# Order of GpSimd's, ScalarE's and VectorE's side work in a fused attention and mixture-of-experts kernel

## The chip, the cores and the metric

The kernel runs on one core of a Trainium2 chip. The metric is the device time of one execution in microseconds. Before the change it is 826.7 us, the median of three runs (825.55 to 826.89).

## The reference

Three parts follow each other. B = 2, H = 8, S = 768, D = 64, 16 clusters; 8 experts of 512 x 1024; 1536 tokens of 512 features.

```python
q_assign = argmax(q_n @ c_n)                 # nearest of 16 centroids, per head
k_assign = argmax(k_n @ c_n)
scores = where(q_assign == k_assign, q @ k.T / sqrt(D), -1e9)
x = softmax(scores) @ v                      # attention, 16 heads of 768 x 64
e = argmax(x @ w_gate)                       # one expert per token, gate = its probability
y = gate * (relu(x @ w1[e]) @ w2[e])
h = y @ w_in
out = (h * tanh(softplus(h))) @ w_out
```

## The kernel before

All products are made to nearly full float32 precision from parts: each operand is split in a rounded high part and the low rest, and two or three matmuls of such parts are added. So every weight and every q and k costs elementwise work ahead of TensorE: a high part (a copy) and a low part (original minus high).

The engines run independent streams, ordered by semaphores that are written out by hand. The stages:

1. Ramp (0 to 42 us). The centroids are normalised, head 0's and head 1's similarities are made (`similarities`, L1406), VectorE finds the nearest centroid of each row (`sim_add`, `sim_first`, `sim_least`, `sim_hot`, L929 to L951), TensorE makes a mask of it and then the row maxima of the masked scores (`maxima`, six pairs of matmuls per head, L1413; `row_maxima`, L966). From these `cap` (L974) makes a table that `cap_turn` (L1332) brings into q1. `keep_busy` (L1326) is filler: transposes of the identity that nobody reads.
2. Attention (to 315 us). `iteration(i)` on TensorE and the loop at L1100 on VectorE do scores, exponentials and products of head i, row maxima of head i+1 and similarities of head i+2. After every second head `turn_x` and `logits` make the router's logits of a group of 128 features. VectorE's line 955 (`cap_evict`) is the first of a head. In its order: `cap_evict`, `k_mask`, row maximum 0, `out_rows` (L982 den to L995 x), row maximum 1, `sim_add`, row maximum 2, `sim_first` (L938 comparison, L940 product), row maximum 3, `sim_least`, maxima 4 and 5, `cap`, `sim_hot`. GpSimd's loop at L597 makes, for m = 2 to 17, the split of head m (`split`, L542 to L545), the sums of v (`v_total`, L554 to L560), and from m = 7 to 14 one chunk of the first expert's weights (`first_weights`, L564 high, L567 low). SP loads q, k, v and the weights' staging slots (four) and moves parts of the split.
3. Router (315 to 335 us). The last head's logits are made first (`last_logits`), then `choose` picks the expert, a scan ranks the tokens, and TensorE turns the ranks into the table of tokens per slot (L1601). GpSimd gathers the rows of x from DRAM by that table (`take`, L615), after SP's store of the last x (`x_stored`). The gates follow (L1191 to L1197, L1607). The first gathered block is transposed (`turn_block`, L1621) and split by VectorE (`split_x`, L1214 and L1216).
4. Experts (335 to 538 us). Blocks of 128 tokens, a loop over blocks inside a loop over pairs of experts (`over_blocks`); each engine reads the first and the last block of an expert from a table in SBUF (`value_load` in `expert_blocks`). Two sets of weights alternate. ScalarE loads and copies the high part of a chunk (`high`, L757 and L817), GpSimd makes the low part (`low_chunk`, L626); the load into a staging slot waits until the low part that used it is done (`w_ready`). GpSimd issues 4 gathers ahead, then up to two after each chunk of expert 1 until `FETCHED` are out, then one per expert.
5. The last two layers (538 to 823 us).

## Time and profile before

| | |
|---|---|
| median of three runs | 826.7 us |
| the profiled execution | 826.0 us |
| its span | 823.2 us |
| mean granted TensorE clock | 0.995 |
| TensorE matmul busy | 795.1 us, 97% |
| VectorE busy | 589.1 us, 72% |
| GpSimd busy | 406.9 us, 49% |
| ScalarE busy | 339.3 us, 41% |

The span is the time from the first to the last record of the profiled execution; 2.8 us of its time lie around it. Busy is the share in which an engine has an instruction; matmuls are pipelined and their ends are modelled, so a busy TensorE can still lose time. A clock of 1.00 is 2.4 GHz, 0.50 is 1.2 GHz. A slice in the view of stretches gives the stretch and its length, then for PE, PEld, DVE, ACT and POOL the busy us and (instructions), then the granted clock, the DMA share and GB/s. In the names PE is TensorE, PEld its weight load, DVE VectorE, ACT ScalarE, POOL GpSimd, SP SyncE.

### The profile page before, as it was taken

How to read it: one execution, taken by the hardware profiler on the slowest of the kernel's cores; microseconds unless marked ns; L12 is line 12 of the kernel's file. 1: busy time of each engine (PE TensorE's matmuls, PEld its weight loads, DVE VectorE, ACT ScalarE, POOL GpSimd, SP SyncE). 2: the span in 40 equal slices, each digit the busy share in tenths (PEclk: the TensorE clock that was granted, in tenths of full speed). 3: DMA queues.
4: the chain of work that ended last, by engine and by line, in shares of the span. 5: the costliest groups of instructions: out<-in, count | busy, mean ns of one | idle time of the engine just before them, and what ended most of it. 6: DMA issues, size and time to landing. Idle time of an engine off the chain costs nothing. (4 is left out here: it accounts for less than half of the span.)

```text
span 823.2 us, 12236 instructions
## 1 busy us (share of the span) xinstructions
PE 795.1 (97%) x4186; PEld 648.8 (79%) x4187; DVE 589.1 (72%) x1059; ACT 339.3 (41%) x511; POOL 406.9 (49%) x300
## 2 busy tenths in 40 slices
PE   7999999999999999999999999989999999999996
PEld 7777776767767767787888888888998998998994
DVE  5676777787876758553544544569998888989884
ACT  3244433333333433124444323074654555554552
POOL 3453456555553001899999779165333322422422
PEclk9999999999999999999999999999999999999998
DMA  6523444333312031677888667370000000100100
GB/s 158 122 57 78 122 109 126 99 103 84 103 38 58 10 122 46 218 249 264 255 266 259 213 217 244 110 232 1 2 1 27 14 0 1 39 1 1 39 1 38
DMA packets 51567, 84.93 MB, mean 103 GB/s; under 512 B 17088, under 2 KB 23232, under 8 KB 51520
## 3 DMA queue, kind: packets, MB, share of 16 engines
q1 hardware_dynamic: 33184, 37.20, 15.8%
q10 hardware_dynamic: 15856, 39.00, 15.3%
q0 software_dynamic: 2480, 8.13, 2.8%
q8 instruction: 26, 0.43, 0.2%
q14 instruction: 21, 0.17, 0.1%
HBM read 60.51 MB, written 10.49 MB: 86 GB/s over the span
## 5 line engine op out<-in xcount | busy, mean ns | idle before, releaser
L626 POOL TENSOR_TENSOR w_lo<-stage,w_hi 128x1024 fp32r<-128x1024 f32 x72 | 171.7, 2416 | 60.5 <-ACT w_hi L817 31.9
L682 POOL TENSOR_TENSOR g_lo<-t_g,g_hi 128x384 fp32r<-128x384 f32 x64 | 69.7, 1090 | 178.4 <-ACT g_hi L856 178.4
L1359 PE MATMUL ps_o<-probs,v 128*65 128x384 f32 x384 | 139.8, 486 | 0.0
L817 ACT CAST w_hi<-stage 128x1024 fp32r<-128x1024 f32 x70 | 72.9, 1049 | 146.8 <-POOL w_lo L626 75.0
L748 ACT ACTIVATE probs<-ps_s 128x768 f32<-128x768 f32 x96 | 77.9, 811 | 128.4 <-PE ps_s L1348 128.4
L966 DVE TENSOR_REDUCE row_max<-ps_w 128x1 f32<-128x768 f32 x92 | 86.5, 953 | 34.2 <-PE ps_w L1413 33.9
L1708 PE MATMUL ps_in<-x_hi,w_hi 128*128 128x384 f32 x256 | 84.2, 337 | 1.7 <-ACT x_hi L845 1.7
L1708 PE MATMUL ps_in<-x_hi,w_lo 128*128 128x384 f32 x256 | 84.2, 336 | 0.0
L1708 PE MATMUL ps_in<-x_lo,w_hi 128*128 128x384 f32 x256 | 84.1, 336 | 0.0
L1359 PEld LDWEIGHTS ps_o<-probs,v 128*65 128x65 f32 x384 | 50.2, 137 | 38.7 <-issue 35.8
L1724 PE MATMUL ps_acc<-w_hi,g_hi 128*128 128x512 f32 x192 | 77.3, 402 | 2.2 <-ACT g_hi L856 1.1
L1726 PE MATMUL ps_acc<-w_lo,g_hi 128*128 128x512 f32 x192 | 75.5, 393 | 0.0
L874 ACT ACTIVATE t_seed<-t_w,two 128x384 f32<-128x384 f32 x64 | 39.5, 617 | 86.4 <-DVE t_w L1309 86.4
L542 POOL TENSOR_TENSOR k<-zkq,zeros 128x768 fp32r<-128x768 f32 x14 | 20.5, 1467 | 101.3 <-DVE q L955 101.2
L1345 PE MATMUL ps_s<-q,k 128*128 128x384 f32 x192 | 65.0, 420 | 1.1 <-ACT probs L748 0.7
L1269 DVE SCALAR_TENSOR_TENSOR t_err<-t_w,t_seed 128x384 f32<-128x384 f32 x64 | 58.0, 907 | 0.7 <-ACT t_seed L876 0.6
L1413 PE MATMUL ps_w<-k,q 80*128 80x384 f32 x184 | 51.5, 371 | 6.8 <-DVE row_max L966 6.5
L1658 PE MATMUL ps_y<-w_hi,ht_hi 128*128 128x512 f32 x128 | 53.5, 418 | 0.0
L1708 PEld LDWEIGHTS ps_in<-x_hi,w_hi 128*128 128x128 f32 x256 | 47.9, 188 | 4.4 <-POOL w_lo L626 1.9
L1735 PE MATMUL ps_acc<-w_hi,g_lo 128*128 128x512 f32 x180 | 50.8, 390 | 0.0
L1658 PE MATMUL ps_y<-w_lo,ht_hi 128*128 128x512 f32 x128 | 50.7, 396 | 0.0
L1658 PE MATMUL ps_y<-w_hi,ht_lo 128*128 128x512 f32 x128 | 50.7, 396 | 0.0
(253 smaller groups left out, 1696.8 us busy)
## 6 DMA issues: line engine op xcount, KB each, us to landing
stage<-in_moe_w_dram ACTq DMA_DIRECT2D x56, 512.0 KB, 4.3
zkq<-in_kq_dram SPq DMA_DIRECT2D x16, 384.0 KB, 3.4
q<-k SPq DMA_DIRECT2D x30, 192.0 KB, 3.4
x_in<-xb SPq DMA_DIRECT2D x17, 256.0 KB, 4.3
y_rows<-y_sb SPq DMA_DIRECT2D x16, 256.5 KB, 4.3
stage<-in_moe_w_dram SPq DMA_DIRECT2D x8, 512.0 KB, 4.7
stage<-in_moe_w_in_dram ACTq DMA_DIRECT2D x8, 512.0 KB, 4.8
stage<-in_moe_w_out_dram ACTq DMA_DIRECT2D x8, 512.0 KB, 4.6
```

Of the source, the lines that this page charges most:

```text
L626: nc.gpsimd.tensor_tensor(w_lo[par][:, c, :], stage[:, c % STAGES, :], w_hi[par][:, c, :].bitcast(F32), ALU.subtract).then_inc(w_ready, 1)
L682: nc.gpsimd.tensor_tensor(g_lo[s % GATES][:], t_g[:], g_hi[s % GATES][:].bitcast(F32), ALU.subtract).then_inc(g_ready, 1)
L748: nc.scalar.activation(probs[j % 2][:].rearrange("p (a c) -> p a c", a=2), ps_s[:, :, 0:HALF], ACT.Exp, scale=SCALE).then_inc(exp_done, 1)
L817: nc.scalar.copy(w_hi[par][:, c, :], stage[:, c % STAGES, :]).then_inc(w_hi_done, 1)
L966: nc.vector.tensor_reduce(row_max[:, j:j + 1], max_place(n, j)[:, :, 0:HALF], AX.XY, ALU.max).then_inc(max_taken, 1)
L1269: nc.vector.scalar_tensor_tensor(t_err[:], w[:], 2.0, seed[:], ALU.add, ALU.mult).then_inc(newton, 1)
L1345: nc.tensor.matmul(ps_s[:, a, 0:HALF], k0[b][:, kk], q0[b][:, qq], start=True, stop=False)
L1359: ins = nc.tensor.matmul(ps_o[0:D + 1, a, 0:HALF], v1[h % 3][:, j, 0:D + 1], probs[j % 2][:, a * HALF:(a + 1) * HALF], start=(j == 0), sto ...
L1658: ins = nc.tensor.matmul(ps_y[:], ht[:, c, :], ww, start=(c == 0 and ht is ht_hi and w is w_hi), stop=(c == FC - 1 and ht is ht_lo))
L1708: ins = nc.tensor.matmul(ps_in[s % 4][:, 0:NT], w[0][:, ch, col:col + P], xx[n % 2][:, c, :], start=(i == 0), stop=(i == 3 * KC - 1))
L1724: nc.tensor.matmul(ps_acc[a][:], g_hi[s % GATES][:, rows], w_hi[1][:, f // 2, cols], start=(f == 0), stop=False)
L1726: nc.tensor.matmul(ps_acc[a][:], g_hi[s % GATES][:, rows], w_lo[1][:, f // 2, cols], start=False, stop=False)
```

## The change

- GpSimd's `split(m)` waits for the one-hot tables of head m-2 instead of for the cap's copy of head m-3. `first_weights` waits, ahead of the high part, for x of the head before and, ahead of the low part, for the two tables of `sim_first`.
- In the ramp, head 1's similarities come ahead of the last pair of maxima instead of the fourth; fillers go from 4 to 2 per pair and from 24 to 14 behind them. ScalarE's preload of a table moves behind its five copies.
- In the router `last_rows` comes ahead of `choose`; `choose` has one comparison fewer; ScalarE writes the last head's x ahead of the exponentials; VectorE makes the low part of chunk 1 of expert 1; `split_x(1, 1)` moves ahead of the operations that end in `rows_ready`; `FETCHED` is 13 instead of 14; TensorE reads the end of expert 0 ahead of the gates' matmuls and runs experts 0 and 1 outside the loop over pairs; fillers go from 18 to 9 and from 6 to 4.

```diff
@@ split, first_weights (GpSimd)
-                    pool.wait_ge(cap_in, m - 2)
+                    pool.wait_ge(nat_m, m - 1)
...
             def first_weights(c):
+                head = c + 4
+                pool.wait_ge(x_ready, head)
                 pool.wait_ge(w0_loaded[c % STAGES], 16 * (c // STAGES + 1))
                 nc.gpsimd.tensor_tensor(w_hi[0][:, c, :], ...)
                 pool.wait_ge(w0_hi, c + 1)
+                pool.wait_ge(sim_chain, 4 * (head + 2) + 3)
                 nc.gpsimd.tensor_tensor(w_lo[0][:, c, :], ...)
@@ gathers and weights of expert 1 (GpSimd)
-            FETCHED = NTT + 2
+            FETCHED = NTT + 1
...
             fetch(4)
+            pool.wait_ge(w_ready, CHUNKS + 1)
+            pool.wait_ge(low_by_v, 1)
+            pool.sem_inc(w_ready, 1)
             for q in range(1, E + 1):
-                for c in range(1 if q == 1 else 0, CHUNKS):
+                for c in range(2 if q == 1 else 0, CHUNKS):
@@ ScalarE
-            nc.scalar.preload_act_table_set("natural_log_exp_and_others")
             act.wait_ge(kq_loaded[0], 16)
...
             nc.scalar.copy(k1[1][:], zkq[1][:]).then_inc(hi_first, 1)
+            nc.scalar.preload_act_table_set("natural_log_exp_and_others")
...
-            act.wait_ge(lg_shift, B)
-            nc.scalar.activation(lg_exp[:], lg_exp[:], ACT.Exp).then_inc(lg_exped, 1)
             act.wait_ge(norm_chain, 4 * NH)
             act.wait_ge(out_taken, NH)
             for t in range(T):
                 ins = nc.scalar.mul(x[:, (B - 1) * T + t, DM - D:DM], fix[:, t, :], rden[:, t:t + 1])
             ins.then_inc(x_ready, 1)
+            act.wait_ge(lg_shift, B)
+            nc.scalar.activation(lg_exp[:], lg_exp[:], ACT.Exp).then_inc(lg_exped, 1)
@@ choose (VectorE)
-                        nc.vector.tensor_tensor(lg_exp[:, bt, :], mine, last(lg_mx[:, bt], E), ALU.subtract
-                                                ).then_inc(lg_shift, 1)
-                        step(nc.vector.tensor_tensor(lg_eq[:], mine, last(lg_mx[:, bt], E), ALU.is_ge))
+                        step(nc.vector.tensor_tensor(lg_exp[:, bt, :], mine, last(lg_mx[:, bt], E), ALU.subtract))
                     elif part == 2:
-                        step(nc.vector.tensor_tensor(lg_id[:], lg_eq[:], mid(iota_e[:], T), ALU.mult))
+                        nc.vector.scalar_tensor_tensor(lg_id[:], lg_exp[:, bt, :], 0.0, mid(iota_e[:], T),
+                                                       ALU.is_ge, ALU.mult).then_inc(lg_shift, 1)
+                        dve.wait_ge(lg_shift, b + 1)
@@ router (VectorE)
             last_logits()
+            last_rows()
             choose(1, range(5))
...
-            last_rows()
             step(nc.vector.tensor_tensor(seen[:], seen[:], hot[:], ALU.subtract))
...
+            dve.wait_ge(w_hi_done, 2)
+            nc.vector.tensor_tensor(w_lo[1][:, 1, :], stage[:, 1, :], w_hi[1][:, 1, :].bitcast(F32),
+                                    ALU.subtract).then_inc(low_by_v, 1)
             nc.vector.memset(offs[:, 0:1], 0.0)
...
             step(nc.vector.tensor_tensor(begun[:], begun[:], mid(gap[:], COLS), ALU.mult))
+            split_x(1, 1)
             step(nc.vector.tensor_reduce(gap_min[:], begun[:], AX.X, ALU.min))
...
-            split_x(1, 1)
             dve.wait_ge(gate_full, 1)
@@ TensorE
                 for j in range(T):
-                    if j == 3:
+                    if j == T - 1:
                         similarities(1)
                     if j >= 3:
-                        keep_busy(4, ps_w[1][:, 1, :])
+                        keep_busy(2, ps_w[1][:, 1, :])
                         pe.wait_ge(max_taken, j - 2)
                     maxima(0, j)
-                keep_busy(24, ps_w[1][:, 1, :])
+                keep_busy(14, ps_w[1][:, 1, :])
...
-            keep_busy(18, ps_s[:, 1, :])
+            pe.wait_ge(table_ready, 1)
+            first_end = pe.value_load(table[0:1, 1:2], min_val=1, max_val=BLOCKS - 2)
+            keep_busy(9, ps_s[:, 1, :])
...
-            keep_busy(6, ps_s[:, 1, :])
+            keep_busy(4, ps_s[:, 1, :])
...
-            over_blocks(pe, block_pe)
+            with pe.Fori(0, first_end) as g:
+                block_pe(g, 0, 0)
+            expert_blocks(pe, block_pe, 1, 1, 0)
+            with pe.Fori(1, E // 2) as ep:
+                for par in range(2):
+                    expert_blocks(pe, block_pe, ep * 2 + par, par, ep)
```

## Rows read from the trace of the kernel before

**Rows 1.** Waits of TensorE, 28 to 300 us (us in total, times, longest)
```profile
PE ps_w L1413 <- DVE row_max L966: 6.5, 8, 1.2
```

**Rows 2.** Timeline of VectorE: start us, us, engine, line, operation, [idle before, releaser]
```profile
78.70 0.95 DVE L955 CAST q<-ps_w 16x768 fp32r<-16x768 f32 x1 [1.91 <-PE ps_w L1332]
95.60 0.95 DVE L955 CAST q<-ps_w 16x768 fp32r<-16x768 f32 x1 [1.26 <-PE ps_w L1332]
...
247.53 0.95 DVE L955 CAST q<-ps_w 16x768 fp32r<-16x768 f32 x1 [0.94 <-PE ps_w L1332]
266.55 0.95 DVE L955 CAST q<-ps_w 16x768 fp32r<-16x768 f32 x1 [1.93 <-PE ps_w L1332]
283.45 0.95 DVE L955 CAST q<-ps_w 16x768 fp32r<-16x768 f32 x1 [1.26 <-PE ps_w L1332]
```

**Rows 3.** Timeline, one head from 133.48 us, and line 938 without GpSimd
```profile
134.60 1.47 POOL L542 TENSOR_TENSOR k<-zkq,zeros 128x768 fp32r<-128x768 f32 x1 [6.95 <-DVE q L955]
...
143.00 0.96 DVE L966 TENSOR_REDUCE row_max<-ps_w 128x1 f32<-128x768 f32 x1 [0.59 <-PE ps_w L1413]
143.37 2.36 POOL L567 TENSOR_TENSOR w_lo<-stage,w_hi 128x1024 fp32r<-128x1024 f32 x1
143.88 2.07 DVE L938 TENSOR_TENSOR sim_eq<-sim,sim_mx 128x192 f32<-128x192 f32 x1
...
147.26 0.98 PE L1413 MATMUL ps_w<-k,q 80*128 80x384 f32 x4 [0.58 <-DVE row_max L966]
...
276.92 0.35 DVE L938 TENSOR_TENSOR sim_eq<-sim,sim_mx 128x192 f32<-128x192 f32 x1
```

**Rows 4.** Timeline of the ramp; then slices of 1 us with the granted clock
```profile
5.33 1.28 ACT L698 ACT_TABLE_LOAD   x1
...
10.66 0.32 ACT L732 COPY sim_lo<-ps_w 128x192 f32<-128x192 f32 x1
...
17.27 0.84 PE L1406 MATMUL ps_w<-cc,q 128*128 128x32 f32 x6 [0.84 <-POOL q L594]
17.51 0.95 DVE L966 TENSOR_REDUCE row_max<-ps_o 128x1 f32<-128x768 f32 x1
...
22.43 3.02 PE L1326 MATMUL ps_w<-ident 128*128 128x128 f32 x24
22.67 0.96 DVE L966 TENSOR_REDUCE row_max<-ps_o 128x1 f32<-128x768 f32 x1 [0.53 <-PE ps_o L1413]
23.94 0.26 DVE L974 SCALAR_TENSOR_TENSOR nat_v<-natm,row_cap 128x96 fp32r<-128x96 f32 x1
25.20 0.61 PE L1332 MATMUL ps_w<-ident_r,nat_v 128*16 128x128 f32 x6
...
19.00:20.00 1.00, 1.00 (x8) 0.97 (x7) 0.32 (x1) 0.14 (x1) 1.00 (x1) 0.74 0.38 135
...
22.00:23.00 1.00, 1.00 (x6) 0.90 (x6) 0.47 (x2) 0.00 (x0) 0.51 (x1) 0.55 1.06 254
```

**Rows 5.** Timeline of the router; third row: DMA issues, size, us to landing
```profile
308.83 1.22 DVE L1007 TENSOR_TENSOR x_w<-x,wxt 128x1024 f32<-128x1024 f32 x1
...
321.62 1.54 ACT L796 ACTIVATE x<-fix,rden 128x64 f32<-128x64 f32 x6 [1.79 <-DVE fix L1056]
...
x_rows<-x SPq DMA_DIRECT2D x1, 384.0 KB, 5.1
...
329.22 1.15 POOL L615 DMA_INDIRECT xb<-x_rows,slot_tok  x1 [11.68 <-DMA x_rows<-x]
329.23 0.43 DVE L1196 TENSOR_TENSOR gate_in<-in_slot,gate_hi 128x240 fp32r<-128x240 f32 x1
...
332.74 0.66 PE L1621 MATMUL ps_x<-ident,xb 128*128 128x128 f32 x4 [0.47 <-DMA xb<-x_rows,slot_tok]
...
334.96 0.49 PE L1633 MATMUL ps_h<-w_hi,xt_hi 128*128 128x512 f32 x1 [1.13 <-DVE xt_hi L1214]
```

**Rows 6.** Timeline of TensorE at its fourth block of the experts
```profile
374.19 1.20 PE L1633 MATMUL ps_h<-w_hi,xt_hi 128*128 128x512 f32 x4 [1.34 <-POOL w_lo L626]
```

More of the change, by code:

```diff
@@ L87, in build @@
         lg_exp = sb("lg_exp", [P, NTT, E])
-        lg_eq = sb("lg_eq", [P, T, E])
         lg_id = sb("lg_id", [P, T, E])
@@ L324, in build @@
         lane_done = sem("lane_done")
+        low_by_v = sem("low_by_v")
         tok_full = sem("tok_full")
@@ L1203, in _ @@
             step(nc.vector.tensor_tensor(begun[:], begun[:], mid(gap[:], COLS), ALU.mult))
-            step(nc.vector.tensor_reduce(gap_min[:], begun[:], AX.X, ALU.min))
-            step(nc.vector.tensor_tensor(row_f[:], gap_min[:], edges[:, 0:COLS], ALU.add))
-            nc.vector.tensor_scalar_min(slot_no[:], col_no[:], float(SLOTS - 1))
-            nc.vector.tensor_copy(slot_row[:], row_f[:])
-            step(nc.vector.tensor_scalar(is_early[:], row_f[:], float(TT * P), None, ALU.is_lt))
-            step(nc.vector.reduce_sum(early_f[:], is_early[:], AX.X))
-            nc.vector.tensor_scalar_max(early[:], early_f[:], float(E)).then_inc(rows_ready, 1)
             def split_psum(hi, lo, ps, chain_value, done):
@@ L1247, in _ @@
             split_x(1, 1)
+            step(nc.vector.tensor_reduce(gap_min[:], begun[:], AX.X, ALU.min))
+            step(nc.vector.tensor_tensor(row_f[:], gap_min[:], edges[:, 0:COLS], ALU.add))
+            nc.vector.tensor_scalar_min(slot_no[:], col_no[:], float(SLOTS - 1))
+            nc.vector.tensor_copy(slot_row[:], row_f[:])
+            step(nc.vector.tensor_scalar(is_early[:], row_f[:], float(TT * P), None, ALU.is_lt))
+            step(nc.vector.reduce_sum(early_f[:], is_early[:], AX.X))
+            nc.vector.tensor_scalar_max(early[:], early_f[:], float(E)).then_inc(rows_ready, 1)
             dve.wait_ge(gate_full, 1)
```

## The prediction

> **What bounds the kernel now.** First the page's busy times: TensorE is busy for 97% of the span, so time can be gained only where TensorE stands still, or where it does filler. The waits of TensorE say where: in the attention it waits 6.5 us for row maxima, in 8 places [rows 1]. The engine's own bookkeeping is modelled, so I take the loss from the pace of the heads. VectorE's line 955 runs once per head and shows it [rows 2]. Two undisturbed ordinary heads take 95.60 - 78.70 = 16.90 and 283.45 - 266.55 = 16.90 us, and an undisturbed head with a group of logits takes 266.55 - 247.53 = 19.02 us. The eight heads between 95.60 and 247.53 are four of each kind: 4 x 16.90 + 4 x 19.02 = 143.68 us would do, and they take 151.93. So 8.25 us are lost there, 1.03 per head.
>
> Those eight are the heads in which GpSimd also makes a chunk of the first expert's weights. The timeline of one shows the cause [rows 3]: GpSimd starts the low part of the chunk at 143.37 (2.36 us, to 145.73). VectorE starts the comparison of the similarities at 143.88 and it takes 2.07 us, ending when GpSimd ends. Without GpSimd the same comparison takes 0.35. Behind it stands row maximum 3, for which TensorE waits 0.58 before its next maxima. So GpSimd's instruction holds one of VectorE's that reads two operands in SBUF. The reduction from PSUM at 143.00, beside the end of the high part and the start of the low one, isn't held (0.96).
>
> **Weight parts (GpSimd).** The high part now waits until VectorE has written x, the low part until both similarity tables are made. Both conditions come in the same head, so nothing of the order changes. In the head shown x is written ahead of the similarities' sum, so the high part starts about when it does now; the tables end, without the stall, at 143.88 + 2 x 0.36 = 144.6. The low part then runs from about 144.7 to 147.1, over row maxima and one reduction, and is done before the cap. GpSimd idles 6.95 us ahead of a split (first row of [rows 3]), so 1.4 us of delay hold up nobody behind it; whoever waits for a low part is SP's load into the same staging slot, four chunks and so four heads later. What is late next: in two of the heads the router's small operations on 48 columns follow. One (lg_exp) can be held by the low part until it ends, some 0.9 us; the undisturbed head has 1.26 us of VectorE idle before its line 955 (last row of [rows 2]), so I price that at nothing. Value: -8.25. Bounds: 0 (the stall only moves) to -8.25.
>
> **Splits (GpSimd).** The wait on the cap's copy becomes a wait on the one-hot tables, at the end of the head before. The split starts some 2.5 us earlier (its idle ends with line 955's work), and its three instructions then end near 137.3 instead of 139.8. That shortens the stall of the small `den` operation, which GpSimd's split holds too. It is worth nothing: 16.90 stands at 78.70, with that stall, and at 266.55, without GpSimd. Queued behind the split are v's sums and the weights, all earlier. SP's copies of the split go out earlier too, and are needed a head later. Value 0.
>
> **Ramp.** Before, row maxima 0 to 2 run back to back to 18.46, and 3, 4 and 5 each wait for TensorE, because two groups of similarities (0.84 for the first) and filler stand ahead of matmul pair 3; the last maximum ends at 22.67 + 0.96 = 23.63 [rows 4]. The cap's table is ready at 24.20, but TensorE is in 24 filler transposes from 22.43, and its cap transposes start at 25.20, a full us late. Now pairs 3 and 4 don't wait for the similarities: maxima 3 and 4 end at 18.46 + 2 x 0.9 = 20.3. The granted clock is low from 19 to 23 (the first and last of four slices stand in [rows 4]: 0.74, then 0.50 twice, then 0.55; 0.50 is 1.2 GHz, 1.00 is 2.4). The similarities start near 18.1, when pair 4 is issued, and take some 1.5 to 19.6. A filler takes 3.02 / 24 = 0.13 us at the high clock and about 0.25 at the low one; two of them and pair 5 (some 1.0) give 21.1; maximum 5 ends at 22.05 and the table is ready at 22.6. The 14 fillers, nine of them at the low clock, end near 23.5. So the cap starts at 23.5 instead of 25.20: -1.7. If the clock stays at 2.4 GHz, all of this ends near 22.2: -3.0. The price is on ScalarE: its table load (1.28) moves from ahead of the five casts to behind them. The casts start up to 1.28 earlier, but one waits for its data near 6.25, so the load ends near 10.85; the copy that opens head 0's similarities starts at 10.66 now, and all after it shifts by 0.2. Value -1.5, bounds -2.8 and +0.2.
>
> **Router.** On VectorE `last_rows` (half a microsecond) moves ahead of `choose`, one short comparison goes, and the old place of `last_rows` is freed. Counts start 0.25 later, and `over` waits for them instead of for `last_rows`: 0 net. ScalarE's six multiplications start when `last_rows` ends, 319.6 instead of 321.62 [rows 5]; the store of x goes out 2 us earlier and lands at 326.3 instead of 323.18 + 5.1 = 328.3. The first gather starts at 329.22 [rows 5]. It also needs the token table, whose cast ends at 328.15. If the 0.9 us between landing and gather belong to the gather itself, it gains 0.15; if they belong to the store, 0.9. I take 0.3. Next, after the four transposes (332.74), VectorE's copy ends at 334.13, yet the first expert matmul starts at 334.96: 0.83 us in which TensorE's sequencer reads two registers. Now one is read earlier and the other is a constant, so those go, less some loop setup: -0.8. VectorE gets 1.22 us more (a low part of 1024 columns, estimated as the product of line 1007, also 1024 columns from SBUF [rows 5]), after the gate. What follows is moved behind the split of x, and had 2.92 us of idle behind it. So -1.1, bounds -1.9 and 0.
>
> The Trainium skill, in GPSIMD Engine Reference, Key points, says that GpSimd shares its SBUF interfaces with VectorE and contends with VectorE instructions that have two SBUF inputs. By that rule alone VectorE's new low part could be held by a gather beside it, up to 1.15 us, which makes 815.7 of the forecast. The row speaks against: `gate_in` with two SBUF inputs starts at 329.23 beside the gather of 329.22 and takes 0.43 [rows 5].
>
> **Fewer fillers at the router.** Between the token matmuls and the experts, 24 fillers become 13. In the ramp the clock fell behind a stretch of narrow matmuls with few fillers [rows 4]. The router's matmuls are narrow too (20 and 40 columns). If the clock falls there, the start of the experts runs at 1.2 GHz for a while as the ramp did, and loses up to what the four slices lost there: 0.26 + 0.50 + 0.50 + 0.45 = 1.7. Value +0.6, bounds 0 and +1.7.
>
> **Expert weights.** TensorE waits 1.34 us before its fourth block, at 374.19, for expert 2's low part [rows 6]. GpSimd has worked almost without a gap since the gathers began, at 4.75 us per chunk of expert 1 (2.36 and two gathers of 0.95 and some 0.3 of waits each). Chunk 1's low part (2.4) now comes from VectorE before GpSimd needs it, one gather (1.25) leaves this stretch, and the gathers start 0.3 earlier: expert 2's parts come 4 us earlier. TensorE arrives 1.1 earlier. So the wait goes whole: -1.4, bounds -1.6 and 0. The gather that is left out is issued later, for a block far from due.
>
> **Sum.** -8.25 - 1.5 - 1.1 + 0.6 - 1.4 = -11.65. The profiled execution took 826.0 (span 823.2 and 2.8 around it), so 814.35; the median of the three runs is 0.7 above it, and I forecast 814.6.
>
> **Rivals.**
> 1. The clock stays high in ramp and router, and the gather gains its 0.9: -8.25 - 2.8 - 1.9 - 1.5 = -14.5, about 811.9. For it: the router stage keeps the high level now, and the ramp's wide pairs come closer together. Against: the ramp's clock fell with more filler than it will have. Chance 0.12.
> 2. The stall moves to another VectorE instruction with two SBUF operands (x, or the router's) and half the attention's gain is given back: -7.5, about 819. For it: x takes 0.95 beside GpSimd. Against: the undisturbed pace doesn't feel `den`. Chance 0.09.
> 3. The clock costs its 1.7, and ramp and router gain half: 817. Against: nothing; two fillers fewer in a stretch that was already thin. Chance 0.12.
> 4. Slower: the low part, now beside row maxima 3 and 4, holds these as it held the comparison. Each head then loses 2.0 us on TensorE's path instead of 1.03: +7.75 instead of -8.25, 830.6. It decides from 1.5 us lost per head. Against: the row maximum at 143.00 in [rows 3], beside GpSimd's two parts. Chance 0.03.
>
> Forecast 0.64. The range 811.3 to 818.2 holds it, rivals 1 and 3, and part of 2. What this kernel's measurement can tell from no change is about 0.2%, 1.7 us: faster by more 0.95, within 0.02, slower 0.03.
>
> **What would show it.** Right: line 938 at 0.35 in all heads and the pace of line 955 at 16.90 and 19.02 throughout; the cap's first transposes near 23.5; first gather near 328.9 less the shift of the stages before; no wait for w_lo at the experts' fourth block. Wrong: a low clock in the first blocks of the experts; line 938 or another of VectorE's held for over a microsecond; a pace above 17.0 or 19.1.

## The result, and the profile after

The kernel after takes 816.75 us, the median of four runs (816.3 to 817.57), against 826.7 before (825.55 to 826.89). The ratio of the two is 0.9893, with a 95% interval of 0.9879 to 0.9908: faster by 1.1%. The forecast was 814.6, with a range of 811.3 to 818.2. So the sign and most of the gain came as worked out, and 2.15 us less than forecast.

The profiled execution took 816.3 us, its span is 814.5, so 1.8 us lie around it and not the 2.8 of before's. The sum must be compared span with span: forecast 814.35 - 2.8 = 811.55, measured 814.5, so 2.95 us are missing inside the span.

| | before | after |
|---|---|---|
| span | 823.2 us | 814.5 us |
| mean granted TensorE clock | 0.995 | 0.990 |
| TensorE matmul busy | 795.1 us, 97% | 795.7 us, 98% |
| VectorE busy | 589.1 us, 72% | 571.0 us, 70% |
| GpSimd busy | 406.9 us, 49% | 403.6 us, 50% |

**Ramp and attention.** The timeline of after has these rows (start us, us, engine, line, operation, and in brackets the idle time before and what ended it). Lines are numbered anew: 955 is now 961, and 1332 is 1342.

```profile
23.54 0.61 PE L1342 MATMUL ps_w<-ident_r,nat_v 128*16 128x128 f32 x6
...
41.14 0.95 DVE L961 CAST q<-ps_w 16x768 fp32r<-16x768 f32 x1 [0.48 <-PE ps_w L1342]
...
93.97 0.95 DVE L961 CAST q<-ps_w 16x768 fp32r<-16x768 f32 x1 [1.26 <-PE ps_w L1342]
...
237.67 0.95 DVE L961 CAST q<-ps_w 16x768 fp32r<-16x768 f32 x1 [0.93 <-PE ps_w L1342]
```

The cap's transposes start at 23.54 (25.20 before, forecast 23.5), and head 1's line 961 at 41.14 instead of 42.77: -1.63. The eight heads from 93.97 to 237.67 take 143.70 us where [rows 2] have 151.93: -8.23 of the -8.25 in the sum. The comparison of line 938, now 944, shows why. This is the view of one line over all 16 heads (minimum, median and maximum in ns):

```profile
L944 DVE TENSOR_TENSOR sim_eq<-sim,sim_mx x16: 346/348/358, 12.3 to 267.1; 128x192 f32<-128x192 f32 x16
```

No head has the 2.07 us of [rows 3] any more. But in the ramp the new order has put another of VectorE's operations beside GpSimd, the first small one of `cap`. These are the rows of after:

```profile
21.18 1.81 POOL L545 TENSOR_TENSOR q<-zkq,k 64x768 fp32r<-64x768 f32 x1
...
21.96 1.05 DVE L977 TENSOR_SCALAR row_cap<-row_max 128x6 f32<-128x6 f32 x1
```

And this is the row of before, with GpSimd idle beside it:

```profile
23.66 0.17 DVE L971 TENSOR_SCALAR row_cap<-row_max 128x6 f32<-128x6 f32 x1
```

The last row maximum ends 1.70 us sooner (21.93 instead of 23.63), but `row_cap` takes 1.05 and ends with GpSimd's split (23.01 and 22.99). So the cap's table is ready at 23.38 instead of 24.20, only 0.82 sooner, where the prediction had 22.6.

**Router and first block.** The timeline of after again, answering to [rows 5]:

```profile
308.22 0.16 DVE L1046 TENSOR_TENSOR den<-den,ps_s 128x6 f32<-128x6 f32 x1 [0.47 <-PE ps_s L1504]
...
309.73 1.54 ACT L800 ACTIVATE x<-fix,rden 128x64 f32<-128x64 f32 x6 [1.84 <-DVE fix L1062]
...
318.37 1.20 PE L1336 MATMUL ps_s<-ident 128*128 128x128 f32 x9 [0.34 <-issue]
...
318.54 1.15 POOL L618 DMA_INDIRECT xb<-x_rows,slot_tok  x1 [10.85 <-DVE slot_tok L1194]
...
319.97 1.22 DVE L1206 TENSOR_TENSOR w_lo<-stage,w_hi 128x1024 fp32r<-128x1024 f32 x1
319.99 2.01 POOL L618 DMA_INDIRECT xb<-x_rows,slot_tok  x1 [0.30 <-issue]
...
320.10 2.43 PE L1619 MATMUL ps_w<-gate_in,at_lane 128*128 128x40 f32 x12 [0.54 <-DVE gate_in L1203]
...
322.37 1.11 PE L1336 MATMUL ps_s<-ident 128*128 128x128 f32 x4
...
323.28 1.06 PE L1633 MATMUL ps_x<-ident,xb 128*128 128x128 f32 x4
...
325.19 2.08 PE L1645 MATMUL ps_h<-w_hi,xt_hi 128*128 128x512 f32 x4
...
327.89 0.18 DVE L1260 TENSOR_TENSOR slot_gate<-ps_w,slot_gate 128x20 f32<-128x20 f32 x1
...
329.05 0.39 PE L1655 MATMUL ps_h<-w_hi,xt_hi 128*128 128x512 f32 x1
...
330.16 0.69 DVE L1234 TENSOR_SCALAR h_sb<-ps_h 128x512 f32<-128x512 f32 x1 [2.09 <-PE ps_h L1645]
```

I count from the last `den` of the attention (318.08 before, 308.22 after), so that what the earlier stages gained drops out. The gather comes 10.32 us behind it instead of 11.14, and it is released by `slot_tok`, no longer by the landing of x: -0.82. Yet the transposes of the first block start at 323.28, 4.74 behind the gather instead of 3.52, and wait for nobody: TensorE itself is late, with its gates' matmuls at 2.43 us. From the transposes to the first expert matmul it is 1.91 instead of 2.22. So that matmul is 16.97 us behind `den` against 16.88, and the gather's gain is gone. Then the first block loses. Its first relu starts at 330.16, 4.97 us behind the matmul, where it was 338.07 - 334.96 = 3.11 (the matmul is in [rows 5]).

The granted clock is the first suspect. In this view a row is a stretch, the busy times of PE, PEld, DVE, ACT and POOL in it, the granted clock, and DMA share and GB/s:

```profile
320.00:321.00 1.00, 0.90 (x6) 0.90 (x6) 1.00 (x2) 0.00 (x0) 1.00 (x1) 0.74 0.43 70
...
327.00:328.00 1.00, 1.00 (x5) 0.81 (x4) 0.89 (x7) 0.63 (x1) 0.92 (x1) 0.84 1.03 385
```

The six slices between stand at 0.50, that is 1.2 GHz; before, the clock was 1.00 in the whole stage. Ahead of the fall TensorE had run short groups with gaps of 0.34 and 0.54 us between them, the nine fillers of 318.37 among them.

Low clock and VectorE's part in the first block's loss can be told apart by the second group of matmuls (L1655 in the rows of after). These are before's rows:

```profile
337.87 0.40 PE L1643 MATMUL ps_h<-w_hi,xt_hi 128*128 128x512 f32 x1
...
338.07 0.69 DVE L1232 TENSOR_SCALAR h_sb<-ps_h 128x512 f32<-128x512 f32 x1 [2.92 <-PE ps_h L1633]
```

Before, the second group starts 2.91 us behind the first expert matmul, in after 3.86: the low clock costs 0.95. The relu starts 0.20 behind the second group before, and 1.11 in after: here VectorE itself is late, by 0.91.

**Experts and last layers.** The third and fourth block's y, once more from the timeline of after:

```profile
364.90 0.75 DVE L1247 TENSOR_SCALAR y_sb<-ps_y,gate_now 128x512 f32<-128x512 f32 x1 [2.10 <-PE ps_y L1670]
...
377.45 0.75 DVE L1247 TENSOR_SCALAR y_sb<-ps_y,gate_now 128x512 f32<-128x512 f32 x1 [2.11 <-PE ps_y L1670]
...
610.94 1.28 DVE L1300 COPY x<-ps_acc 128x512 f32<-128x512 f32 x2
...
680.06 1.88 DVE L1300 COPY x<-ps_acc 128x512 f32<-128x512 f32 x3
```

The fourth y comes 12.55 us behind the third, the pace of all blocks; before it was 14.17, and the wait of [rows 6] is gone. The last two rows bring a surprise. The last layers have the same code, but from their first matmul (530.62) to the first x copy it is 80.32 us instead of 79.68, and to the next 69.12 instead of 68.71.

The span falls by 8.7: -1.63 (ramp), -8.23 (attention), +0.09 (router), +1.84 (first block), -1.62 (fourth block), -0.2 (other blocks), +1.07 (last layers).

### The profile page after: what moved, and what is told of

The parts are those of the page before. It is cut to its first block and busy times, and to the rows that moved or that the text cites. A ratio compares the mean times of both kernels' runs of the same rounds, so it can differ in the third digit from the quotient of the medians.

```text
span 814.5 us, 12189 instructions
## 1 busy us (share of the span) xinstructions
PE 795.7 (98%) x4159; PEld 650.5 (80%) x4160; DVE 571.0 (70%) x1058; ACT 339.4 (42%) x511; POOL 403.6 (50%) x299
## 5 line engine op out<-in xcount | busy, mean ns | idle before, releaser
L629 POOL TENSOR_TENSOR w_lo<-stage,w_hi 128x1024 fp32r<-128x1024 f32 x71 | 169.4, 2412 | 62.6 <-ACT w_hi L823 32.2
L1279 DVE SCALAR_TENSOR_TENSOR t_err<-t_w,t_seed 128x384 f32<-128x384 f32 x64 | 58.9, 921 | 0.7 <-ACT t_seed L882 0.6
```

Source lines behind the costliest of these rows:

```text
L629: nc.gpsimd.tensor_tensor(w_lo[par][:, c, :], stage[:, c % STAGES, :], w_hi[par][:, c, :].bitcast(F32), ALU.subtract).then_inc(w_ready, 1)
```

## The experiments

Each kernel was compared with the kernel before in the same session; ratios and their intervals are against it, and a ratio of 0.001 is 0.8 us. To compare where the time goes I use one table of distances in us, all of them differences of rows as above: from the last `den` to the first gather and to the first expert matmul, from there to the first y, from the third y to the fourth, and in the last layers to the first x copy and from it to the second. "Low" is the time at 1.2 GHz between 315 and 335 us, from slices of 1 us.

| kernel | to gather | to matmul | to first y | third to fourth y | last, first x | second x | low |
|---|---|---|---|---|---|---|---|
| before | 11.14 | 16.88 | 12.86 | 14.17 | 79.68 | 68.71 | 0 |
| after | 10.32 | 16.97 | 14.70 | 12.55 | 80.32 | 69.12 | 6.8 |
| e1_gp_waits | 11.18 | 16.95 | 12.87 | 13.90 | 79.69 | 68.67 | 3.4 |
| e2_low_wait | 11.19 | 16.92 | 12.83 | 16.17 | 79.69 | 68.69 | 0 |
| e3_ramp_pe | 11.18 | 17.01 | 12.87 | 14.26 | 79.72 | 68.69 | 3.4 |
| e7_peel | 11.27 | 17.21 | 12.86 | 14.19 | 79.71 | 68.67 | 3.4 |
| e9_store | 10.43 | 16.20 | 12.85 | 13.99 | 79.67 | 69.05 | 0 |
| e10_low_v | 11.18 | 17.10 | 12.85 | 12.56 | 79.83 | 68.70 | 0 |
| e4_fill | 10.30 | 17.21 | 15.45 | 12.54 | 80.34 | 69.14 | 3.4 |
| e5_rows_first | 10.32 | 16.45 | 14.23 | 12.53 | 80.28 | 68.74 | 6.8 |
| e6_no_low_v | 10.31 | 16.17 | 14.79 | 12.54 | 80.26 | 68.74 | 3.4 |
| e8_best | 10.32 | 17.03 | 13.68 | 12.53 | 80.30 | 69.38 | 6.8 |
| e12_lean | 10.32 | 16.59 | 14.10 | 12.91 | 80.30 | 68.76 | 6.8 |
| e11_last | 10.32 | 17.23 | 13.20 | 12.54 | 82.75 | 69.02 | 6.8 |

### GpSimd's waits alone

```diff
-                    pool.wait_ge(cap_in, m - 2)
+                    pool.wait_ge(nat_m, m - 1)
...
             def first_weights(c):
+                pool.wait_ge(x_ready, c + 4)
...
                 pool.wait_ge(w0_hi, c + 1)
+                pool.wait_ge(sim_chain, 4 * (c + 6) + 3)
```

> The kernel before with GpSimd's three new waits alone (splits behind VectorE's table, low weight parts behind VectorE's chain, high parts behind x). Theory: all of the attention stage's gain and nothing else comes from here: eight heads 151.93 -> 143.70, so -8.2 us, some 818.5. Rival (the stall is freed only together with the rest of the change, or the ramp and router give more than their rows show): less than -6 us, above 820.5.

> The kernel before with one of the three waits, the one that holds GpSimd's low weight part behind VectorE's two-operand instructions of the head. Theory: the 2.07 us multiply beside the 2.36 us weight part is the whole stall, so this wait alone gives the same -8.2 us, some 818.5. Rival (the splits and the high part held VectorE too): it gives clearly less than all three waits together, by 1 us or more.

With all three waits: 817.21 us, 0.9899 (0.9883 to 0.9915). With the last one alone: 817.54 us, 0.9904 (0.9889 to 0.9919). Line 956 of the kernel with the one wait:

```profile
94.45 0.95 DVE L956 CAST q<-ps_w 16x768 fp32r<-16x768 f32 x1 [1.26 <-PE ps_w L1333]
...
238.16 0.95 DVE L956 CAST q<-ps_w 16x768 fp32r<-16x768 f32 x1 [0.93 <-PE ps_w L1333]
```

That is 143.71 us for the eight heads, with three waits 143.73. So the whole gain of the attention hangs on one wait ahead of one GpSimd instruction, and the splits and the high part are worth nothing, as forecast. Of after's 9.95 us about 8 come from here.

### The ramp, TensorE's part alone

```diff
-                    if j == 3:
+                    if j == T - 1:
                         similarities(1)
...
-                        keep_busy(4, ps_w[1][:, 1, :])
+                        keep_busy(2, ps_w[1][:, 1, :])
...
-                keep_busy(24, ps_w[1][:, 1, :])
+                keep_busy(14, ps_w[1][:, 1, :])
```

> The kernel before with TensorE's part of the ramp alone: the similarities after the last transposes and fewer fillers (2 and 14), ScalarE's table load left where it was. Theory: the ramp's -1.63 us is TensorE's order, and the moved table load cost 0.46 us of it (the first low split 11.12 against 10.66), so this gives -2.1 us, some 824.6. Rival A: the table load is hidden, it gives -1.6 us. Rival B: the first head needs the similarities where they were, and it gives 0.

823.14 us, 0.9979 (0.9969 to 0.9989): 0.9 to 2.6 us, about 1.7. The interval holds the theory's 2.1 and rival A's 1.6. The profiles have to be compared with care, since the same ramp differs from execution to execution. The one-wait kernel has before's ramp, and its profile shows no low clock there:

```profile
24.03 0.61 PE L1333 MATMUL ps_w<-ident_r,nat_v 128*16 128x128 f32 x6
...
41.63 0.95 DVE L956 CAST q<-ps_w 16x768 fp32r<-16x768 f32 x1 [0.48 <-PE ps_w L1333]
```

Head 1 comes at 41.63 instead of 42.77 with nothing changed in the ramp. This experiment's profile has no low clock either and comes at 40.44, 1.19 sooner. But 0.49 of that is older than TensorE's new order: VectorE's first maximum of the similarities starts at 11.36 here and at 11.85 in the one-wait kernel. From there to head 1 it is 29.08 us here and 29.78 there, so at the high clock the new order brings 0.70. Part of what it gains is lost again to the held `row_cap`: TensorE waits 1.28 us for the cap's table here, and 1.29 in e6_no_low_v, whose ramp is that of after without a low clock.

Before and after have 3.4 us of low clock each in the ramp. Counted in the same way they take 42.77 - 11.40 = 31.37 us and 41.14 - 11.87 = 29.27: 2.10 for the order. The other 0.47 of the -1.63 is the later start, which is what this theory had put on the moved table load. The load is at least part of it. In after it ends at 11.11 and the copy that opens the similarities starts at 11.12; over seven profiles each, the first maximum starts at 11.30 to 11.85 with the load where it was (mean 11.50) and at 11.53 to 12.31 with it moved (mean 11.89). A single pair of profiles can't show these 0.4 us.

### More filler at the router

```diff
-            keep_busy(9, ps_s[:, 1, :])
+            keep_busy(18, ps_s[:, 1, :])
...
-            keep_busy(4, ps_s[:, 1, :])
+            keep_busy(6, ps_s[:, 1, :])
```

> The kernel after with the fillers of before at the router (18 and 6 in place of 9 and 4). Theory: the clock stays at 1.00 from 320 to 328 us, and the first expert block wins back what the 1.2 GHz there cost it: -0.5 to -1.5 us against after, some 815.5. Rival A: the fall comes from the last head's earlier end and not from the fillers, then the clock falls again and the time is that of after (816.7). Rival B: the clock stays high but the block was held by the late load of the next rows and VectorE's late entry: no gain, or a loss of up to 0.5 where the fillers stand ahead of the gate's transposes.

817.01 us, 0.9898 (0.9883 to 0.9914), no gain on after. The clock falls all the same, from 318 to 321, and is back before the first expert matmul at 324.94. And the first block is slower than ever, 15.45. Its rows on VectorE:

```profile
327.44 0.18 DVE L1260 TENSOR_TENSOR slot_gate<-ps_w,slot_gate 128x20 f32<-128x20 f32 x1
330.42 0.69 DVE L1234 TENSOR_SCALAR h_sb<-ps_h 128x512 f32<-128x512 f32 x1 [2.80 <-issue]
```

The idle time is put down to issue, that is, to nobody else. Between `slot_gate` and its first instruction in the loop over blocks VectorE needs 2.8 us (register reads and loop setup). This is rival B. It isn't always that long: in e6_no_low_v the same stretch is 2.08, also put down to issue. Before, it stood as 2.92 us "waiting for TensorE", from 335.15 to 338.07. That wait was real, as the relu follows the second group of matmuls by 0.20 in all kernels where VectorE is in time, but it covered the entry. So the slack was 0.1 to 0.8 us and not 2.92.

### Row numbers ahead of the split

```diff
             step(nc.vector.tensor_tensor(begun[:], begun[:], mid(gap[:], COLS), ALU.mult))
+            step(nc.vector.tensor_reduce(gap_min[:], begun[:], AX.X, ALU.min))
...
+            nc.vector.tensor_scalar_max(early[:], early_f[:], float(E)).then_inc(rows_ready, 1)
...
             split_x(1, 1)
-            step(nc.vector.tensor_reduce(gap_min[:], begun[:], AX.X, ALU.min))
...
-            nc.vector.tensor_scalar_max(early[:], early_f[:], float(E)).then_inc(rows_ready, 1)
```

> The kernel after with VectorE's seven operations on the row numbers back ahead of the split of the first x block (they end before that block is turned). Theory: VectorE enters the block loop late in after, because these operations stand between the split and the loop; the time from the first expert matmul to the first y falls from 14.70 us to the 12.86 us of before, so -1.8 us against after, some 815.0. Rival: the loss is the 1.2 GHz stretch; then the interval stays above 14 us where the clock falls, and the gain is under 0.5 us.

814.43 us, 0.9864 (0.985 to 0.9878), 2.4 us below after by the ratios, and the intervals don't meet. The profile shows 1.3 of it in its span, and doesn't bear out the theory's size. `slot_gate` now ends at 325.69 and VectorE waits in the loop, so the stretch of 2.8 is covered; the first y still comes 14.23 us behind the first matmul, since the clock is low until 328. Here the rival holds for 1.4 us. Late entry and low clock lie over each other: take the low clock away alone (e4_fill) and nothing is gained, take the late entry away alone and 0.5 is. The rest of this kernel's gain in the profile is 0.5 at the first matmul (16.45) and 0.4 in the last layers.

### Without VectorE's low part

```diff
-            FETCHED = NTT + 1
+            FETCHED = NTT + 2
...
-                for c in range(2 if q == 1 else 0, CHUNKS):
+                for c in range(1 if q == 1 else 0, CHUNKS):
...
-            nc.vector.tensor_tensor(w_lo[1][:, 1, :], stage[:, 1, :], w_hi[1][:, 1, :].bitcast(F32),
-                                    ALU.subtract).then_inc(low_by_v, 1)
```

> The kernel after with the low weight part of chunk 1 back on GpSimd and one gather more ahead of the rest, as in before. Theory: the second gather takes 0.95 us again instead of 2.01, but nobody on the path waits for it, so the router stage gives nothing; the fourth expert block's wait of 1.3 us comes back, so +1.6 us against after, some 818.4. Rival: the longer gather held the first block; then the router stage gains 1.06 us and the sum is +0.5, some 817.3.

815.57 us, 0.9888 (0.9872 to 0.9904). Both theories wanted a slower kernel, and it is level with after (0.9893) or a little better. The reason is in its y rows:

```profile
319.87 0.95 POOL L618 DMA_INDIRECT xb<-x_rows,slot_tok  x1 [0.30 <-issue]
...
364.04 0.75 DVE L1241 TENSOR_SCALAR y_sb<-ps_y,gate_now 128x512 f32<-128x512 f32 x1 [2.09 <-PE ps_y L1664]
...
376.58 0.75 DVE L1241 TENSOR_SCALAR y_sb<-ps_y,gate_now 128x512 f32<-128x512 f32 x1 [2.10 <-PE ps_y L1664]
```

12.54 us: the wait ahead of the fourth block hasn't come back. In the kernels that have it, the fourth block starts at nearly the same time behind the first gather: 374.19 - 329.22 = 44.97 before, 44.73 in e1_gp_waits, 45.42 in e2_low_wait, 45.15 in e3_ramp_pe, 45.21 in e7_peel, 44.83 in e9_store. GpSimd's list sets that time, whatever TensorE does ahead. In after the first block is late by 1.8 us against an earlier gather, so TensorE arrives when the list is done with or without VectorE's help. The gain at the fourth block and the loss at the first are the same microseconds.

### VectorE's low part alone

```diff
-            FETCHED = NTT + 2
+            FETCHED = NTT + 1
...
-                for c in range(1 if q == 1 else 0, CHUNKS):
+                for c in range(2 if q == 1 else 0, CHUNKS):
...
+            nc.vector.tensor_tensor(w_lo[1][:, 1, :], stage[:, 1, :], w_hi[1][:, 1, :].bitcast(F32),
+                                    ALU.subtract).then_inc(low_by_v, 1)
```

> The kernel before with only the low weight part of chunk 1 on VectorE. Theory: GpSimd's list is one part of 2.4 us shorter, so the fourth block's wait of 1.3 us goes: third to fourth y 12.5 us in place of 14.2, -1.6 us, some 823.5. The second gather takes 2.01 us beside VectorE's part and costs nothing, as the first block's transposes wait for the first gather only. Rival: what the fourth block waits for is another chunk whose gathers stay in front of it, then the wait stays above 1 us and the gain is under 0.4.

824.38 us, 0.9984 (0.9972 to 0.9997): 0.2 to 2.3 us, about 1.3. The y rows:

```profile
372.92 0.75 DVE L1252 TENSOR_SCALAR y_sb<-ps_y,gate_now 128x512 f32<-128x512 f32 x1 [2.09 <-PE ps_y L1665]
...
385.48 0.75 DVE L1252 TENSOR_SCALAR y_sb<-ps_y,gate_now 128x512 f32<-128x512 f32 x1 [2.12 <-PE ps_y L1665]
```

12.56 instead of 14.17. So with a punctual first block the low part does take the wait away, as forecast. The second gather took 1.26 us here, as it started 0.43 before VectorE's part ended.

### The store of x alone

```diff
-            act.wait_ge(lg_shift, B)
-            nc.scalar.activation(lg_exp[:], lg_exp[:], ACT.Exp).then_inc(lg_exped, 1)
...
             ins.then_inc(x_ready, 1)
+            act.wait_ge(lg_shift, B)
+            nc.scalar.activation(lg_exp[:], lg_exp[:], ACT.Exp).then_inc(lg_exped, 1)
...
             last_logits()
+            last_rows()
             choose(1, range(5))
...
-            last_rows()
```

> The kernel before with only the last head's x ahead of the exponentials on ScalarE, and VectorE's last rows ahead of the choice. Theory: the first gather leaves the x store's landing behind and waits for slot_tok alone: from the router's first den to the gather 10.4 us instead of 11.14, and everything behind it, the fourth expert block too, comes 0.7 to 0.8 us earlier: some 824.4 against 825.2. Rival: the earlier gather is used up before the fourth block (it waits for GpSimd's low parts that come no earlier), 0 to -0.2 us. The last stage tells too: 79.7 us as in before, or 80.3 as in after, if this edit shifts it.

825.07 us, 0.9993 (0.9982 to 1.0003): the time alone can't tell it from nothing. The profile can:

```profile
330.14 1.15 POOL L615 DMA_INDIRECT xb<-x_rows,slot_tok  x1 [10.96 <-DVE slot_tok L1188]
```

The gather waits for `slot_tok` and comes 10.43 us behind `den` instead of 11.14. The first expert matmul follows it (16.20, -0.68), and the fourth y is 68.11 behind `den` instead of 68.97, which is the theory's size. This profile's ramp had more low clock than before's (head 1 at 44.35 instead of 42.77), which hides it in the span. At the router it had none. The gather is nearly as early as in after (10.43 against 10.32), and the first expert matmul comes 0.77 us sooner (16.20 against 16.97). So some 0.8 us of after's router go with its low clock, though other edits differ too.

### TensorE's loop and early read alone

```diff
+            first_end = pe.value_load(table[0:1, 1:2], min_val=1, max_val=BLOCKS - 2)
...
-            over_blocks(pe, block_pe)
+            with pe.Fori(0, first_end) as g:
+                block_pe(g, 0, 0)
+            expert_blocks(pe, block_pe, 1, 1, 0)
+            with pe.Fori(1, E // 2) as ep:
+                for par in range(2):
+                    expert_blocks(pe, block_pe, ep * 2 + par, par, ep)
```

> The kernel before with only TensorE's early read of the first expert's end and its block loop written out for the first two experts (four copies of the block in its program in place of two). Theory: the last stage, whose code is the same, is 1.0 us longer in after because TensorE's program is longer ahead of it: from the first matmul of the last stage to the first x copy 80.3 us in place of 79.7, and to the next 69.1 in place of 68.7; the early read gives at most 0.8 us at the first expert matmul. Sum +0.2 to +0.9 us against before, some 825.5. Rival: the last stage stays at 79.7 and 68.7, and the time falls by the read, -0.2 to -0.8 us.

825.66 us, 1.0011 (1.0001 to 1.0021): if anything slower. The theory on the last layers falls: they take 79.71 and 68.67 as in before. From the transposes (332.61) to the first matmul (333.99) it is 1.38 us instead of 2.22. But the transposes start 4.56 us behind the gather instead of 3.52, without a wait: part of the 18 fillers and of the gates' matmuls in front of them ran at 1.2 GHz. e1_gp_waits has the same low clock and no early read:

```profile
325.25 0.60 PE L1623 MATMUL ps_x<-ident,xb 128*128 128x128 f32 x4
...
325.88 0.69 DVE L1216 CAST xt_hi<-ps_x 128x512 fp32r<-128x512 f32 x1 [1.68 <-PE ps_x L1623]
...
326.83 1.20 PE L1635 MATMUL ps_h<-w_hi,xt_hi 128*128 128x512 f32 x4 [0.55 <-DVE xt_hi L1216]
```

Its transposes are 4.19 behind the gather and 1.58 ahead of the matmul (4.18 and 1.65 in e3_ramp_pe). So where the transposes are late, most of the 0.83 us that the prediction saw behind VectorE's copy is gone by itself. The early read brings 0.2 to 0.3 there and delays the transposes by 0.4. From the gather to the first expert matmul it takes 5.94 us, against 5.77 and 5.83 in those two and 5.74 before. No profile shows the early read without a low clock.

### Three parts another way, and a kernel without VectorE's part

The first kernel is e5_rows_first with this besides:

```diff
-            dve.wait_ge(w_hi_done, 2)
-            nc.vector.tensor_tensor(w_lo[1][:, 1, :], stage[:, 1, :], w_hi[1][:, 1, :].bitcast(F32),
...
             nc.vector.tensor_scalar_max(early[:], early_f[:], float(E)).then_inc(rows_ready, 1)
+            dve.wait_ge(w_hi_done, 2)
+            nc.vector.tensor_tensor(w_lo[1][:, 1, :], stage[:, 1, :], w_hi[1][:, 1, :].bitcast(F32),
...
-            first_end = pe.value_load(table[0:1, 1:2], min_val=1, max_val=BLOCKS - 2)
...
-            with pe.Fori(0, first_end) as g:
...
+            over_blocks(pe, block_pe)
```

> The kernel after with three parts taken another way: the row operations ahead of the split, VectorE's low weight part behind them (away from the second gather), and TensorE's block loop as in before without the early read. Theory: -1.8 us of the first block, -1.0 us of the last stage, up to +0.6 us for the read: 814.4 to 815.0, below both kernels. Rival A: the early read was worth its 0.8 us: the last stage gains and the router loses, 815.3 or more. Rival B: the low weight part in its later place holds the fourth gather or the split, and the first expert matmul comes up to 1 us later.

814.88 us, 0.987 (0.9855 to 0.9885). It has the row numbers first, the low part behind them and no early read. 1.9 us below after, but not below e5_rows_first: the first y comes sooner behind the first matmul (13.68), but that is late (17.03), and the last layers keep their 0.6 and 0.7. The last layers' surplus doesn't come from TensorE's written-out loop and early read, then. And two of its rows settle what the early read is worth in after:

```profile
324.20 0.69 DVE L1223 CAST xt_hi<-ps_x 128x512 fp32r<-128x512 f32 x1 [0.75 <-PE ps_x L1630]
...
324.95 2.06 PE L1642 MATMUL ps_h<-w_hi,xt_hi 128*128 128x512 f32 x4
```

The matmul starts 0.06 us behind the end of the copy, with both registers read in the old place. In after it is 0.06 too (325.13 and 325.19). So there the early read brings nothing.

The second joins the diffs of e5_rows_first and e6_no_low_v.

> The kernel after with the row operations ahead of the split and without VectorE's low weight part (e5_rows_first and e6_no_low_v together). Theory: the fourth y comes no sooner than 57.8 us behind the first gather (GpSimd's list), whatever the first block does, and that is where e5_rows_first and e6_no_low_v have it (57.9 and 58.2), so this one is equal to e5_rows_first within 0.4 us, some 814.4; if the first block is fast, a wait stands again ahead of the fourth. Rival: VectorE's part is needed as soon as the first block is fast, then it is 1 us or more slower than e5_rows_first.

815.0 us, 0.9867 (0.9851 to 0.9883), level with e5_rows_first. Its third and fourth y are 12.91 apart, so 0.4 of the wait is back. By the ratios the two differ by 0.2 us, so the theory held.

### One more wait, in the last layers

The surplus of the last layers has a trace. The timeline of after, where the two kernels part:

```profile
603.18 1.02 POOL L688 TENSOR_TENSOR g_lo<-t_g,g_hi 128x384 fp32r<-128x384 f32 x1 [3.21 <-ACT g_hi L862]
603.50 1.11 DVE L1279 SCALAR_TENSOR_TENSOR t_err<-t_w,t_seed 128x384 f32<-128x384 f32 x1
```

And the same step in e1_gp_waits:

```profile
604.62 1.43 POOL L684 TENSOR_TENSOR g_lo<-t_g,g_hi 128x384 fp32r<-128x384 f32 x1 [3.22 <-ACT g_hi L858]
604.62 0.55 DVE L1271 SCALAR_TENSOR_TENSOR t_err<-t_w,t_seed 128x384 f32<-128x384 f32 x1
```

It is the attention's pair again: where GpSimd starts first, VectorE's product of two SBUF operands takes 1.11 us, where they start together it takes 0.55 and GpSimd pays. So the same cure suggests itself.

```diff
                 pool.wait_ge(gh_made, s + 1)
+                if s < STEPS - 1:
+                    pool.wait_ge(newton, 2 * s + 3)
```

> e5_rows_first with one wait more in the last stage: GpSimd's low part of the gated values starts behind VectorE's two-operand product of the next step (0.55 us by itself, 1.0 to 1.4 in 39 of the 64 steps of after, beside GpSimd's 1.0 us). Theory: these products go back to 0.55 us and the +1.1 us that the last stage took against before goes with them: -0.5 to -1.2 us against e5_rows_first (814.4), some 813.6. Rival: TensorE bounds the stage and the late low part makes it wait for g_lo, or holds VectorE's next two-operand instruction instead: no gain, or a loss of 1 us and more.

817.87 us, 0.9902 (0.9887 to 0.9917), 3.1 us slower than e5_rows_first, from which it differs in this wait alone. The view of the line shows that the wait does its work, the view of TensorE's waits what it costs (us in total, times, longest):

```profile
L1280 DVE SCALAR_TENSOR_TENSOR t_err<-t_w,t_seed x64: 545/548/559, 535.6 to 801.3; 128x384 f32<-128x384 f32 x64
...
PE ps_acc L1742 <- ACT g_hi L864: 1.9, 3, 0.7
PE ps_acc L1742 <- DVE x L1301: 1.7, 3, 1.1
```

In after the same line read 546/1028/1400. All 64 products are short now, and the first tile takes 82.75 us instead of 80.28. In e5_rows_first the same two waits of TensorE are 0.7 and 0.4 us, so they have grown by 2.5. The rival was right: here nobody on the path waited for these products. By which path GpSimd's later part brings the waits isn't shown. Nor are long products new in after, as before's view of the line shows:

```profile
L1269 DVE SCALAR_TENSOR_TENSOR t_err<-t_w,t_seed x64: 545/1009/1414, 546.8 to 808.6; 128x384 f32<-128x384 f32 x64
```

In sum they take 58.0 us before and 58.9 in after.

## Why the prediction was right, and where not

- **Weight parts.** Right, in mechanism and size: -8.23 for -8.25, by the low part's wait alone. Rival 4, row maxima held beside the moved low part, didn't come: the pace is 16.90 and 19.0 throughout.
- **Splits.** Nothing, as said.
- **Ramp.** -1.63 for -1.5, with a low clock of 3.4 us as was taken. But two misses cancel in part: the order brought 2.1 and not 1.7, and the start came 0.47 later and not 0.2. The cap's table was forecast for 22.6 and came at 23.38, as GpSimd's split held `row_cap`; the stall that rival 2 had moving in the attention moved in the ramp. Without the low clock the order brings 0.7, so the sum's "-3.0" at 2.4 GHz was out of reach: there the cap's transposes came at 22.92 (e3_ramp_pe) and 23.49 (e6_no_low_v), not at 22.2. The timed runs give 1.7 on average.
- **Router.** This step failed: -1.1 was forecast, +0.09 came, outside its bounds. The gather gained 0.82 and not the 0.3 that I took; the 0.9 us belonged to the store (rival 1's half). The early read was to bring 0.8 and brings nothing in after, where TensorE comes late to the transposes, as e8_best shows. And the sum had no price for a low clock ahead of the experts: TensorE reached the transposes 1.2 us later than the rows of x (318.54 + 3.52 = 322.06, against 323.28), with its gates' matmuls at 2.43 us instead of 1.52. "What follows had 2.92 us of idle behind it" was the misread row. Most of that idle covered VectorE's own entry into the loop, and the seven operations moved in front of it were not free.
- **Fewer fillers, clock.** The low clock came. +0.6 was taken for the first block; the rows give 0.95 for it there, and the late entry 0.91, together about the 1.84 that were lost. Where the late entry is gone, the first block loses 0.3 to 1.4 us. That fewer fillers cause the low clock isn't shown. With 24 fillers the clock also fell in four of eight profiles (e1, e3, e7, e4), each time for 3.4 us, and with 13 in all six, five times for 6.8.
- **Expert weights.** -1.62 for -1.4, so the size is right. The reason given is only half of it: VectorE's part brings it when the first block is in time, and in after it would have come without.
- **Last layers.** Nothing was forecast, +1.07 came. The kernels built on after have at least 80.3 us to the first x copy, those built on before 79.7 to 79.8; the second distance varies in both (69.05 in e9_store, 68.74 in e5_rows_first). In the step shown the extra time stands in VectorE's product beside GpSimd's low part. Which edit sets it off stays open: GpSimd's waits, TensorE's ramp, loop and early read, the earlier x and VectorE's low part don't do it alone, and the fillers and the order of the row numbers don't undo it. ScalarE's moved table load, the comparison that `choose` lost and pairs of edits weren't tried.

By terms in the span: router 1.2, first block beyond the 0.6 taken for the clock 1.24, last layers 1.07, against 0.1 gained in the ramp, 0.2 at the fourth block and 0.2 in the other blocks; that is the 2.95 missing. One microsecond came back by the smaller rest around the span. The forecast also added only 0.25 us to the sum of 814.35 where it named 0.7 between the profiled execution and the median; with that it would have been 815.05.

The time measured is nearest to rival 3, which had 817 and a chance of 0.12: the clock costs its 1.7, and ramp and router gain half. Its clock did come (0.95 in the first block and some 0.8 ahead of it), its halved ramp did not, and the router gained nothing.

## What to carry to other kernels

A GpSimd instruction can hold a VectorE instruction with SBUF operands beside it until it ends, and a wait ahead of GpSimd cures it. This pays only where someone on the path waits for VectorE; in the last layers the same cure cost 3 us. Work that comes sooner can fall beside a GpSimd instruction that it used to miss, as `row_cap` did in the ramp. An idle time that the profile puts down to a wait may cover an engine's own loop entry: before moving work in front of it, look in which other kernel the same stretch stands as "issue". Two kernels whose clocks fell at different times are compared row by row, as the early read shows, which seemed to gain 0.84. And when one stage's bound is another engine's list (here 45 us behind the first gather), gains and losses ahead of it are not added, the later of the two counts.

## What the runs showed of the hardware

Of GpSimd and VectorE either can be the one held. In the attention of before VectorE started second and was (2.07 us for 0.35), in the step of e1_gp_waits above both start at once and GpSimd is (1.43 for 1.02). The Trainium skill, in SBUF — State Buffer, section "SBUF: two separate sides", describes an exclusive lock that the first of the two gets for its whole instruction; the rows above agree.

Unexpected was that it holds a gather as well. GpSimd's second gather took 2.01 us in after, e4_fill and e11_last, 0.02 to 0.03 us behind VectorE's low part of 1.22 us, and 0.95 wherever that part was away. The prediction weighed the other direction, a gather that holds VectorE's low part, and that didn't come: in e8_best a gather starts at 322.20 and the part at 322.21, and this takes 1.25. Nor is the held gather certain: in e5_rows_first the part started 0.02 us ahead of the gather, as in after, and the gather took 0.95. On the path it cost nothing that could be seen, as the first block waits for the first gather alone.

A wait of TensorE can cost more than itself. In e2_low_wait the fourth block waited 1.82 us for GpSimd, and right behind that the clock fell (the row is a stretch, as above):

```profile
366.00:367.00 1.00, 1.00 (x3) 0.73 (x3) 0.00 (x0) 0.63 (x1) 1.00 (x1) 0.50 0.97 291
```

Its third and fourth y are 16.17 us apart, 3.6 more than the pace of 12.55, where before with its 1.34 lost 1.6.
